# Attention and two expert layers on one core: first scores on direct keys, TensorE's MLP code inside both branches, second expert's weights asked for without the gather

## The chip, the cores and the metric

The kernel runs on one core of a Trainium2 chip. The time is the device time of one execution in microseconds (us). A core has TensorE (PE, matmuls and transposes), VectorE (DVE), ScalarE (ACT), GpSimd (POOL) and SyncE (SP, here only DMA requests). Each engine runs its own program; they meet at semaphores.

## What is computed

```python
scores = scale * q @ k.T + bias          # B=2, H=8, S=768, D=64
keep   = is_global | is_local            # the first 8 keys, and the last 96
a      = softmax(where(keep, scores, -1e9)); x = a @ v
h = x @ w_in; g = max(h, 0) + alpha * min(h, 0); x2 = g @ w_out   # 1536x512, 2048 wide
logits = x2 @ w_gate + modality_bias[modality_id]   # 8 experts, the best one each
out    = gate * (relu(x2 @ w1[e]) @ w2[e])
```

## The kernel before, in words

**Attention.** A pair is two heads, so there are 8 pairs of 768 queries. Queries and keys are turned by TensorE into `q_T` and `k_T` (64 rows of a head by 768). A pair goes in three blocks of two query tiles. For a query tile `t` above 0 the keys are a window of 256: the first 32 keys and the 224 behind column `t*128-96`, which GpSimd copies together into `k_win` (`windows`). For tile 1 that window is the columns 0 to 255 of `k_T` itself. `scores` writes `SB`, VectorE adds the bias and takes the minimum (`t_sc`, `neg_m`), ScalarE takes exponentials (`p_sc`), TensorE turns them (`turn_p`), ScalarE copies (`p_T`), TensorE multiplies with the values (`values`), VectorE normalises (`normalise`), and GpSimd splits the result into a high and a low part (`x_hl`, signals `x_high`, `x_low`).

**Two paths.** The windowed path is only right for small limits. GpSimd works out a flag (`flag_i`, signal `flag_ready`) from the inputs `n_global` and `n_local`, and each engine reads it (`windowed`) and branches with If and Else. The Else path, full attention, doesn't run with these inputs. What follows attention stands behind both paths.

**First pair.** Before the branch TensorE runs `keep_busy(4)`, which multiplies a constant tile, turns the first two tiles of k and q, runs `keep_busy(1)`, and turns the rest (two `turn_in`). ScalarE copies these to `k_T` and `q_T` (signal `turned_out`), and GpSimd builds `k_win`.

**MLP.** Four groups of 384 tokens. In a group, 16 chunks `j` of the width 2048: `up` multiplies 128 columns of `w_in`, `hidden` on VectorE takes the activation and splits it into `h_h` and `h_l`, `down` multiplies with 128 rows of `w_out`. Each product is three matmuls (`thrice`: high by high, high by low, low by high). In the first group the weights come as 32 pieces (two per chunk) through a ring of four buffers, and are split too: the first four by VectorE (`split_ahead`, signals `ahead_high`, `ahead_low`), the rest by ScalarE (high part, `w_high`) and GpSimd (low part, `w_low`). These two start when all of attention is done (`attention_done`, set behind the last `x_low`). Two `up` run inside the end of attention (`up_ahead`). Then come `down(0)`, `down(1)`, a wait for `attention_done`, `up(2)`, `up(3)`, `down(2)`.

**Routing and experts.** After group 3 VectorE and TensorE work out which token goes to which expert and in which place. The experts run over 15 tiles of 128 gathered tokens. GpSimd gathers rows (`gather`) from `x2_scratch`; SyncE loads the weights of the next expert into `stage` in 8 pieces of 512 KB (`load_expert`), ScalarE and VectorE split them into `wts`. TensorE runs `keep_warm`, matmuls whose result is not used, where it would wait.

Of the kernel before, what the change touches and what calls it, by code (L numbers as in the profile page):

```python
# [5 lines left out]
F32 = mybir.dt.float32  # L6
# [15 lines left out]
def bass_attention_moe_kernel(nc: bass.Bass, q, k, v, n_global, n_local, w_in, w_out, alpha,  # L22
# [36 lines left out]
    with ExitStack() as ctx:  # L59
# [67 lines left out]
        v_win = sb("v_win", [P, 2, QT - 1, 2, DH], stack=ld)  # L127
# [27 lines left out]
        k_win = sb("k_win", [P, 2, QT - 1, WIN], stack=fa)  # L155
# [173 lines left out]
        AHEAD = 2  # L329
        order0 = [FC - AHEAD + p for p in range(AHEAD)] + list(range(FC - AHEAD))  # L330

        def low_part(i):

            return (ahead_low, i + 1) if i < 2 * AHEAD else (w_low, i - 2 * AHEAD + 1)

# [13 lines left out]
        def _(sp):  # L349
# [12 lines left out]
            def load_v(n):  # L362
                for i in range(2):
                    sp.dma_start(v_raw[:, n % 2, :, i], pair_of(v, n, i)).then_inc(v_in[n % 2], 16)
                    sp.dma_start(v_win[GL:P, n % 2, :, i], pair_of(v, n, i)[GL:P, 0:QT - 1]).then_inc(v_in[n % 2], 16)
                    sp.dma_start(v_win[0:GL, n % 2, :, i], pair_of(v, n, i)[0:GL, 0:1].broadcast_to([GL, QT - 1, DH])
                                 ).then_inc(v_in[n % 2], 16)
# [65 lines left out]
            for g in range(NG):  # L433
# [6 lines left out]
                if g == GPB - 1:  # L440


                    sp.wait_ge(w_low, 2 * FC - 2 * AHEAD)
                    load_expert(0, 0)
# [3 lines left out]
            sp.wait_ge(x_gathered, 16)  # L448
# [6 lines left out]
        def _(act):  # L455
# [74 lines left out]
            def group(g, first=False, last=False):  # L530
                for j in range(FC):
                    if first and j >= AHEAD:
                        for m in range(2):
# [90 lines left out]
        def _(pool):  # L624
# [37 lines left out]
            pool.tensor_scalar(fl(2), fl(0), float(GL), None, ALU.is_le).then_inc(flag_step, 1)  # L662
            pool.tensor_scalar(fl(3), fl(1), float(LMAX), None, ALU.is_le).then_inc(flag_step, 1)
            flags[0] += 2
            flag(pool.tensor_scalar(fl(4), fl(1), 1.0, None, ALU.is_ge))
            flag(pool.tensor_tensor(fl(5), fl(2), fl(3), ALU.mult))
            flag(pool.tensor_tensor(fl(5), fl(5), fl(4), ALU.mult))
            pool.tensor_copy(flag_i[:], fl(5)).then_inc(flag_ready, 1)

            def windows(n, par, t0, t1, first=False):  # L670

                if t0 == 0:
# [3 lines left out]
                    glob = k_T[:, par:par + 1, 0:GL].broadcast_to([P, QT - 1, GL])  # L676
                    one = ones_gl[:].unsqueeze(1).broadcast_to([P, QT - 1, GL])
                    pool.tensor_tensor(k_win[:, par, :, 0:GL], glob, one, ALU.mult).then_inc(k_win_ready, 1)
                for t in range(max(t0, 1), t1):
                    if first and t == 2:  # L680
                        pool.wait_ge(turned_out, 4)
                    pool.tensor_copy(k_win[:, par, t - 1, GL:WIN], k_T[:, par, t * P - P + GL:t * P + P]
# [30 lines left out]
            pool.wait_ge(attention_done, 1)  # L713
            pool.iota(size[:], [[0, E], [P, NT]], 0, 0, **exact).then_inc(sizes_made, 1)
# [6 lines left out]
            for j in range(2 * AHEAD, 2 * FC):  # L721

                pool.wait_ge(w_high, j - 2 * AHEAD + 1)
                m, o = j % 2 * 2, order0[j // 2]
                pool.tensor_tensor(mlp_w(o, m + 1), ring[:, j % RING], mlp_w(o, m).bitcast(F32), ALU.subtract
                                   ).then_inc(w_low, 1)
# [45 lines left out]
        def _(dve):  # L772
# [60 lines left out]
            def split_ahead(i):  # L833
                dve.wait_ge(ring_in[i], 16)
                w = lambda part: mlp_w(order0[i // 2], i % 2 * 2 + part)
                dve.tensor_copy(w(0), ring[:, i]).then_inc(ahead_high, 1)
                dve.wait_ge(ahead_high, i + 1)
                tt(w(1), ring[:, i], w(0).bitcast(F32), ALU.subtract).then_inc(ahead_low, 1)
# [612 lines left out]
```

## Time and profile before

| | |
|---|---|
| median of 3 runs | 618.58 us (618.49 to 619.17) |
| profiled execution: its time | 619.54 us |
| profiled execution: its span, first to last instruction | 617.7 us |
| TensorE busy | 596.2 us |
| VectorE, ScalarE, GpSimd busy | 325.4, 188.1, 125.1 us |
| mean granted TensorE clock | 0.990 |

Times in the trace count from the start of the span. "Idle before, releaser" is the time in which an engine had nothing to run, and the instruction that ended it. Matmuls overlap, so a row of several ends a little later than its last issue. PEq, DVEq, SPq are the sequencers of the engines: they read branches and registers, and hand instructions on to the engine.

### The profile page before, as it was taken

Reading aid. Unit: us, or ns where it says so; the run is one execution under the profiler, and the core shown is the slowest. Engines: PE = TensorE matmul, PEld = TensorE weight load, DVE = VectorE, ACT = ScalarE, POOL = GpSimd, SP = SyncE. Lnnn points to the kernel's source line nnn. Section 1 sums busy time; section 2 is a strip of 40 time slices with the busy share of each in tenths; the row PEclk is TensorE's granted clock in tenths of the full one; section 3 lists DMA queues with packets and bytes.
Section 4 is the critical chain, followed back from the end, with each engine's and each line's share of the span. In section 5 each row is a group of like instructions: output and inputs, shape, how many; then the busy total and the mean of one; then the engine's idle time right before and its main releaser. Section 6 shows DMA issues by size and latency. Waiting matters only on the chain.

```text
span 617.7 us, 10821 instructions
## 1 busy us (share of the span) xinstructions
PE 596.2 (97%) x3350; PEld 498.0 (81%) x3351; DVE 325.4 (53%) x814; ACT 188.1 (30%) x437; POOL 125.1 (20%) x200
## 2 busy tenths in 40 slices
PE   8999999899999999999999999999999999999996
PEld 4777777788989988899989999877777777777774
DVE  4877787687544464545644577547222228622211
ACT  4988887442010000100000220116222137521121
POOL 5444543996000000000000000010211121211120
PEclk9999999999999999999999999879999999999999
DMA  7865642463010000800010000139311117211110
GB/s 169 182 145 101 145 127 58 133 187 92 1 51 1 1 1 1 314 8 0 0 51 0 0 1 1 51 106 400 125 36 49 34 34 255 72 42 42 34 36 28
DMA packets 76588, 48.09 MB, mean 78 GB/s; under 512 B 54799, under 2 KB 62991, under 8 KB 76560
## 3 DMA queue, kind: packets, MB, share of 16 engines
q1 hardware_dynamic: 72336, 40.03, 22.4%
q0 software_dynamic: 2480, 7.34, 3.6%
q10 hardware_dynamic: 1744, 0.39, 0.3%
q8 instruction: 12, 0.20, 0.1%
q14 instruction: 16, 0.13, 0.1%
HBM read 41.46 MB, written 7.08 MB: 79 GB/s over the span
## 4 chain that ended last, share of the span: by engine, by line
PE 86%; DVE 5%; issue 4%; ACT 2%; DMA 2%; DVEq 1%; SPq 0%; ACTq 0%
PE wide L1160 13%; PE wide L1162 11%; PE wide L1161 11%; PE bank L1160 10%; PE bank L1162 10%; PE bank L1161 10%; PE wide L1148 9%; PE bank L1222 4%; PE wide L1202 3%; PE wide L1327 2%; PE wide L1155 1%; ACT p_sc L501 1%; DMA stage<-in_moe_w 1%; PE bank L1214 1%; DVE h_l L846 1%
## 5 line engine op out<-in xcount | busy, mean ns | idle before, releaser
L843 DVE TENSOR_SCALAR h_act<-bank,alpha_sb 128x384 f32<-128x384 f32 x62 | 38.3, 617 | 109.9 <-PE bank L1162 109.9
L1160 PE MATMUL bank<-x_hl,wts 128*128 (+1 forms) x248 | 85.3, 344 | 0.0
L1162 PE MATMUL bank<-x_hl,wts 128*128 (+1 forms) x248 | 83.5, 337 | 0.0
L1161 PE MATMUL bank<-x_hl,wts 128*128 (+1 forms) x248 | 83.3, 336 | 0.0
L1160 PE MATMUL wide<-wts,h_h 128*128 128x512 f32 x192 | 75.8, 395 | 4.1 <-DVE h_l L846 2.8
L731 POOL DMA_INDIRECT xg<-x_scratch,src_i x16 | 16.7, 1047 | 292.0 <-DVE src_i L1078 256.3
L1162 PE MATMUL wide<-wts,h_l 128*128 128x512 f32 x192 | 75.9, 395 | 0.0
L1161 PE MATMUL wide<-wts,h_h 128*128 128x512 f32 x192 | 75.7, 394 | 0.0
L1160 PE MATMUL wide<-wts,hg_h 128*128 x120 | 51.4, 428 | 5.2 <-DVE hg_l L1114 5.2
L1114 DVE TENSOR_TENSOR hg_l<-wide,hg_h 128x512 fp32r<-128x512 f32 x30 | 20.7, 690 | 64.8 <-ACT hg_h L595 48.9
L1160 PE MATMUL bank<-wts,xg_h 128*128 x120 | 48.7, 406 | 0.5 <-DVE xg_l L1102 0.5
L1160 PEld LDWEIGHTS bank<-x_hl,wts 128*128 128x128 f32 x248 | 46.6, 188 | 1.6
L1161 PEld LDWEIGHTS bank<-x_hl,wts 128*128 128x128 f32 x248 | 46.7, 188 | 1.6
L1162 PE MATMUL wide<-wts,hg_l 128*128 x120 | 47.1, 392 | 0.0
L1162 PE MATMUL bank<-wts,xg_l 128*128 x120 | 46.9, 391 | 0.0
L1160 PEld LDWEIGHTS wide<-wts,h_h 128*128 128x128 f32 x192 | 36.1, 188 | 13.5 <-DVE h_l L846 3.5
L1161 PE MATMUL wide<-wts,hg_h 128*128 x120 | 46.9, 391 | 0.0
L1161 PE MATMUL bank<-wts,xg_h 128*128 x120 | 46.9, 390 | 0.0
L501 ACT ACTIVATE p_sc<-t_sc,neg_m 128x256 f32<-128x256 f32 x96 | 46.4, 488 | 1.4 <-DVE neg_m L892 1.4
L1162 PEld LDWEIGHTS bank<-x_hl,wts 128*128 128x128 f32 x248 | 46.5, 188 | 0.0
L846 DVE TENSOR_TENSOR h_l<-h_act,h_h 128x384 fp32r<-128x384 f32 x64 | 43.5, 680 | 2.2
L1162 PEld LDWEIGHTS wide<-wts,h_l 128*128 128x128 f32 x192 | 36.0, 188 | 7.8
(203 smaller groups left out, 1021.3 us busy)
## 6 DMA issues: line engine op xcount, KB each, us to landing
stage<-in_moe_w SPq DMA_DIRECT2D x32, 512.0 KB, 6.6
ring<-in_moe_w_in SPq DMA_DIRECT2D x16, 256.0 KB, 2.8
ring<-in_moe_w_out SPq DMA_DIRECT2D x16, 256.0 KB, 2.7
v_raw<-in_v SPq DMA_DIRECT2D x16, 192.0 KB, 2.6
x_scratch<-x2row SPq DMA_DIRECT2D x4, 768.0 KB, 3.5
k_raw<-in_k SPq DMA_DIRECT2D x14, 192.0 KB, 3.0
q_raw<-in_q SPq DMA_DIRECT2D x14, 192.0 KB, 3.3
v_win<-in_v SPq DMA_DIRECT2D x16, 120.0 KB, 2.5
```

What stands on the lines that cost most here:

```text
L501: act.activation(p_sc[:, bp, i, a, 0:w], t_sc[:, bp, i, a, 0:w], ACT.Exp, bias=neg_m[:, bp, 2 * i + a:2 * i + a + 1], scale=-1.0, accum_ou ...
L731: pool.indirect_dma_start(xg[:], None, x2_dram, bass.IndirectOffsetOnAxis(ap=src_i[:, t:t + 1], axis=0)).then_inc(x_gathered, 16)
L843: link(ts(h, acc, 0.0, alpha_sb[:, j:j + 1], ALU.min, ALU.mult))
L846: tt(h_l, h, h_h.bitcast(F32), ALU.subtract).then_inc(hT_ready, 1)
L1114: tt(part(hg_l), wide[0][:, u * 512:(u + 1) * 512], part(hg_h).bitcast(F32), ALU.subtract).then_inc(hg_low, 1)
L1148: last = pe.transpose(dst[:, i * P:(i + 1) * P], src, ident[:])
L1160: pe.matmul(acc, lhs[0], rhs[0], start=start, stop=False)
L1161: pe.matmul(acc, lhs[0], rhs[1], start=False, stop=False)
L1162: return pe.matmul(acc, lhs[1], rhs[0], start=False, stop=stop)
L1202: last_ = pe.matmul(SB[:, i, a], q_T[half, par, t * P:(t + 1) * P], keys, start=True, stop=True)
L1222: last_ = pe.matmul(OB[bp][i * DH:i * DH + DH, t % 2 * P:t % 2 * P + P], vals, p_T[:, bp, i, a * WIN + c * P:a * WIN + c * P + P], start=c ...
L1327: last = pe.matmul(wide[1][:, 512 + a * E:512 + (a + 1) * E], x2T_last[a][:, c * P:(c + 1) * P] if last_group else x2T[:, c], wg_sb[:, c], ...
```

## The change

Three parts, and small things with them.

1. **Start.** Query tile 1 takes its keys from `k_T` and its values from `v_raw`; `k_win` and `v_win` lose their first window. The flag's computation has four instructions, not seven. TensorE has `keep_busy(3)` at first. The first `scores` stand ahead of the turning of the rest (`turn_rest`), which moved behind the branch, and the scaling of the rest of q went from ScalarE to VectorE (`queries_rest`).
2. **Branch.** TensorE's whole program after attention is a function `after_attention` that is written out at the end of the windowed path and again at the end of the Else path. In the first group its order is `down(0)`, `up(2)`, `down(1)`, `up(3)`, `down(2)`; `up(2)` and `up(3)` wait for the normalised blocks whose banks they take, and not for `attention_done`. VectorE splits five pieces ahead (`PIECES`), not four; ScalarE and GpSimd start with the sixth. GpSimd makes `size` and `ahead` (tables for routing) after the weights, not before.
3. **Experts.** SyncE asks for the second expert's weights without the wait for the first gather.

```diff
+        PIECES = 2 * AHEAD + 1
-            sp.wait_ge(x_gathered, 16)
             with sp.Fori(1, E) as o:
...
             act.mul(q_T[:, 0, 0:256], TB[0][:, 256:512], SCORE).then_inc(turned_out, 1)
+            flag = windowed(act)
             act.wait_ge(turned_in, 2)
             act.copy(k_T[:, 0, 256:S], TB[1]).then_inc(turned_out, 1)
-            act.wait_ge(turned_in, 3)
-            act.mul(q_T[:, 0, 256:S], TB[0], SCORE).then_inc(turned_out, 1)
-            with act.If(windowed(act) == 1):
+            with act.If(flag == 1):
...
-            pool.tensor_scalar(fl(2), fl(0), float(GL), None, ALU.is_le).then_inc(flag_step, 1)
-            pool.tensor_scalar(fl(3), fl(1), float(LMAX), None, ALU.is_le).then_inc(flag_step, 1)
-            flags[0] += 2
-            flag(pool.tensor_scalar(fl(4), fl(1), 1.0, None, ALU.is_ge))
-            flag(pool.tensor_tensor(fl(5), fl(2), fl(3), ALU.mult))
-            flag(pool.tensor_tensor(fl(5), fl(5), fl(4), ALU.mult))
-            pool.tensor_copy(flag_i[:], fl(5)).then_inc(flag_ready, 1)
+            flag(pool.tensor_scalar(fl(2), fl(0), float(GL), None, ALU.is_le))
+            flag(pool.tensor_scalar(fl(3), fl(1), float(LMAX), fl(2), ALU.is_le, ALU.mult))
+            pool.tensor_scalar(flag_i[:], fl(1), 1.0, fl(3), ALU.is_ge, ALU.mult).then_inc(flag_ready, 1)
...
+            def queries_rest():
+
+                dve.wait_ge(turned_in, 3)
+                dve.wait_ge(turned_out, 4)
+                ts(q_T[:, 0, 256:S], TB[0], SCORE, None, ALU.mult).then_inc(turned_out, 1)
...
                 normalise(BLOCKS * NP - 2, 0)
+                split_ahead(2 * AHEAD)
                 normalise(BLOCKS * NP - 1, 1)
                 hidden_ahead(1)
...
-            keep_busy(4)
+            keep_busy(3)
...
+                        if first and j < AHEAD:
+
+                            if windowed_path:
+                                pe.wait_ge(att_done, BLOCKS * NP + 1 + j)
+                            nxt(AHEAD + j)
...
-                            keys = k_win[half, par, t - 1] if t else k_T[half, par, 0:WIN]
+                            keys = k_win[half, par, t - 2] if t > 1 else k_T[half, par, 0:WIN]
...
+                        if first and not u:
+                            turn_rest()
...
                 up_ahead(1, range(DC // 2, DC))
+                after_attention(True)
             with pe.Else():
+                turn_rest()
```

TensorE's program at the start, before; the matmuls from `ident` are the turnings, those from `warm` are `keep_busy`, those with `q_T` the scores.

```order
L1155 MATMUL wide<-warm 128x512 x4
L1148 MATMUL wide<-ident,k_raw 128x128 x2
L1148 MATMUL wide<-ident,q_raw 128x128 x2
L1155 MATMUL wide<-warm 128x512
L1148 MATMUL wide<-ident,k_raw 128x128 x4
L1148 MATMUL wide<-ident,q_raw 128x128 x4
...
L1196 COMPARE_AND_BRANCH
L1202 MATMUL wide<-k_win,q_T 128x256 x2
L1202 MATMUL wide<-k_T,q_T 128x256 x2
```

The same place of TensorE's program now.

```order
L1161 MATMUL wide<-warm 128x512 x3
L1154 MATMUL wide<-ident,k_raw 128x128 x2
L1154 MATMUL wide<-ident,q_raw 128x128 x2
L1161 MATMUL wide<-warm 128x512
L303 TENSOR_LOAD flag_i
L303 ISA x2
L1354 COMPARE_AND_BRANCH
L1360 MATMUL wide<-k_T,q_T 128x256 x4
L1154 MATMUL wide<-ident,k_raw 128x128 x4
L1154 MATMUL wide<-ident,q_raw 128x128 x4
```

The eight turnings moved from ahead of the flag's reading to behind the first scores, and these read no `k_win`.

TensorE's program from the last `up` of attention into the MLP, before; rows with `wts,h_h` are a `down`, rows with `bank<-x_hl` an `up`.

```order
L1162 MATMUL wide<-x_hl,wts 128x384
L1258 UNCONDITIONAL_BRANCH
L1160 MATMUL wide<-wts,h_h 128x512 [waits hT_ready,ahead_low,x2_copied]
...
L1160 MATMUL wide<-wts,h_h 128x512 [waits hT_ready,ahead_low]
...
L1160 MATMUL bank<-x_hl,wts 128x384 [waits hT_ready,w_low,attention_done]
...
L1160 MATMUL bank<-x_hl,wts 128x384 [waits hT_ready,w_low]
...
L1160 MATMUL wide<-wts,h_h 128x512 [waits hT_ready,w_low]
```

The same place now.

```order
L1168 MATMUL wide<-x_hl,wts 128x384
L1166 MATMUL wide<-wts,h_h 128x512 [waits hT_ready,ahead_low,x2_copied]
...
L1166 MATMUL bank<-x_hl,wts 128x384 [waits hT_ready,ahead_low,att_done]
...
L1166 MATMUL wide<-wts,h_h 128x512 [waits hT_ready,ahead_low]
...
L1166 MATMUL bank<-x_hl,wts 128x384 [waits hT_ready,w_low,att_done]
...
L1166 MATMUL wide<-wts,h_h 128x512 [waits hT_ready,w_low]
```

The branch between the two is gone (the Else path with its branch stands elsewhere), and each `up` now has a `down` ahead of it and behind it.

## Rows read from the trace of the kernel before

**Rows 1.** The page, part 1: busy time of the engines.

```profile
PE 596.2 (97%) x3350; PEld 498.0 (81%) x3351; DVE 325.4 (53%) x814; ACT 188.1 (30%) x437; POOL 125.1 (20%) x200
```

**Rows 2.** The timeline of the first 14 us: start, us, engine, line, operation [idle before].

```profile
1.50 6.74 PE L1155 MATMUL wide<-warm 128*128 128x512 f32 x8 [1.50 <-DVE warm L782]
...
6.82 0.49 POOL L666 TENSOR_TENSOR flag_p<-flag_p 128x1 f32<-128x1 f32 x1
...
7.97 0.58 POOL L668 CAST flag_i<-flag_p 128x1 int32<-128x1 f32 x1
...
8.54 0.63 DVE L830 TENSOR_SCALAR bias_t<-distw 128x384 f32<-128x384 f32 x2
...
10.02 0.58 ACT L468 COPY k_T<-wide 128x512 f32<-128x512 f32 x1 [0.64 <-PE wide L1148]
...
10.58 0.70 PE L1202 MATMUL wide<-k_win,q_T 64*128 64x256 f32 x4 [0.16 <-issue]
10.66 1.31 POOL L682 COPY k_win<-k_T 128x224 f32<-128x224 f32 x4 [0.37 <-ACT k_T L468]
...
11.75 0.42 DVE L892 CUSTOM_DVE_ANT_0 t_sc<-wide,bias_t 128x256 f32<-128x256 f32 x1 [2.58 <-PE wide L1202]
...
13.10 1.13 PE L1202 MATMUL wide<-k_win,q_T 64*128 64x256 f32 x8 [1.38 <-DVE neg_m L892]
...
20.19 0.68 DVE L859 TENSOR_SCALAR q_T<-wide 128x512 f32<-128x512 f32 x1
```

**Rows 3.** TensorE's sequencer at L303 (flag read): durations ns min/median/max, first and last start.

```profile
L303 PEldq TENSOR_LOAD <-flag_i x1: 489/489/489, 9.4 to 9.4; - x1
```

**Rows 4.** TensorE's sequencer at L1196 between 100 and 112 us: the taken branch.

```profile
L1196 PEldq COMPARE_BRANCH  x1: 3487/3487/3487, 106.0 to 106.0; - x1
```

**Rows 5.** The chain of waits from 104 to 113 us: start, us, what.

```profile
108.25 1.36 issue
```

**Rows 6.** The timeline around attention's end, VectorE, GpSimd and TensorE.

```profile
100.71 0.77 DVE L838 TENSOR_TENSOR wts<-ring,wts 128x512 fp32r<-128x512 f32 x1
...
107.46 0.42 DVE L879 TENSOR_TENSOR xf<-bank,o_T 128x256 f32<-128x256 f32 x1 [1.32 <-ACT o_T L486]
...
110.15 6.56 POOL L725 TENSOR_TENSOR wts<-ring,wts 128x512 fp32r<-128x512 f32 x5
...
116.10 0.62 DVE L843 TENSOR_SCALAR h_act<-bank,alpha_sb 128x384 f32<-128x384 f32 x1 [5.54 <-PE bank L1162]
...
117.74 1.52 DVE L846 TENSOR_TENSOR h_l<-h_act,h_h 128x384 fp32r<-128x384 f32 x1
...
119.40 0.47 PE L1160 MATMUL wide<-wts,h_h 128*128 128x512 f32 x1 [1.26 <-DVE h_l L846]
...
120.41 1.46 DVE L845 CAST h_h<-h_act 128x384 fp32r<-128x384 f32 x1
```

**Rows 7.** Waits of SyncE's queue from 400 to 420 us: us in total, times, longest.

```profile
SPq L449 <- DMA xg<-x_scratch,src_i: 2.2, 1, 2.2
```

**Rows 8.** The chain of waits at the first expert tile.

```profile
406.06 4.00 DMA xg<-x_scratch,src_i
...
412.49 6.32 DMA stage<-in_moe_w
```

**Rows 9.** The timeline in the first expert tile.

```profile
418.92 1.05 ACT L568 CAST wts<-stage 128x1024 f32 x1 [0.31 <-DMA stage<-in_moe_w]
...
422.31 0.50 PE L1160 MATMUL wide<-wts,hg_h 128*128 x1 [0.71 <-DVE hg_l L1114]
```

**Rows 10.** Stretches: busy of each engine, PEclk (granted clock), DMA share, GB/s.

```profile
12.00:14.00 2.00, 0.90 (x8) 0.76 (x8) 0.95 (x8) 1.51 (x7) 0.00 (x0) 1.00 0.62 141
...
409.00:412.00 3.00, 3.00 (x8) 2.39 (x9) 0.18 (x1) 0.00 (x0) 0.00 (x0) 0.50 0.08 23
```

**Rows 11.** The sequencers at L59, the program's end: durations, first and last start.

```profile
L59 PEldq DRAIN  x1: 8/8/8, 613.1 to 613.1; - x1
L59 POOLq DRAIN  x1: 4001/4001/4001, 613.5 to 613.5; - x1
```

More of the change, by code:

```diff
@@ L154, in bass_attention_moe_kernel @@
         k_T = sb("k_T", [P, 2, S], stack=fa)
-        k_win = sb("k_win", [P, 2, QT - 1, WIN], stack=fa)
+        k_win = sb("k_win", [P, 2, QT - 2, WIN], stack=fa)
         bias_t = sb("bias_t", [P, H, 2, WIN], stack=fa)
@@ L950, in _ @@
                 dve.wait_ge(attention_done, 1)
-                for i in range(2 * AHEAD):
+                for i in range(PIECES):
                     split_ahead(i)
@@ L1220, in values @@
                             for i in range(2):
-                                vals = v_win[:, par, t - 1, i] if t and c == 0 else v_raw[:, par, t, i]
+                                vals = v_win[:, par, t - 2, i] if t > 1 and c == 0 else v_raw[:, par, c if t == 1 else t, i]
                                 last_ = pe.matmul(OB[bp][i * DH:i * DH + DH, t % 2 * P:t % 2 * P + P], vals,
@@ L1235, in pair @@
                         scores(u, par)
+                        if first and not u:
+                            turn_rest()
                         if u == 2:
@@ L1315, in turn_row @@
-            def turn_row(g, a):
-                if isinstance(g, int) and g == NG - 1 and a == 1:
-                    pe.wait_ge(x2_middle, 1)
-                else:
-                    pe.wait_ge(x2_copied, 2 * g + (3 if a < 2 else 4))
-                turn(wide[2][:, a % 2 * 512:a % 2 * 512 + 512], [x2row[:, a, c * P:(c + 1) * P] for c in range(DC)],
-                     x2_turned)
-            def logits(g, a, last_group=False):
-                pe.wait_ge(x2T_ready, g * GT + a + 1)
-                for c in range(DC):
-                    last = pe.matmul(wide[1][:, 512 + a * E:512 + (a + 1) * E], x2T_last[a][:, c * P:(c + 1) * P] if last_group else x2T[:, c], wg_sb[:, c],
-                                     start=c == 0, stop=c == DC - 1)
-                last.then_inc(logits_ready, 1)
@@ L1331, in count_experts @@
-            def count_experts(g):
-                pe.wait_ge(hot_ready, g + 1)
-                hots = eh[:, bass.ds(g * GT, GT)].rearrange("p a e -> p (a e)")
-                for m, w in enumerate((tri_r, ones_r)):
-                    last = pe.matmul(wide[1][:, 512 + (m + 1) * GT * E:512 + (m + 2) * GT * E], w[:], hots,
-                                     start=True, stop=True)
-                last.then_inc(ranks_ready, 1)
-            group(0, first=True)
-            with pe.Fori(1, NG) as g:
-                group(g)
@@ L1343, in keep_warm @@
-            def keep_warm(n):
-                for _ in range(n):
-                    pe.matmul(banks[1][:], mlp_w(FC - 1, 0)[:, 0:P], mlp_w(FC - 1, 1), start=True, stop=True)
-            keep_warm(4)
-            turn_row(NG - 1, 0)
-            turn_row(NG - 1, 1)
-            keep_warm(2)
-            logits(NG - 1, 0, last_group=True)
-            turn_row(NG - 1, 2)
-            logits(NG - 1, 1, last_group=True)
-            logits(NG - 1, 2, last_group=True)
-            keep_warm(5)
-            count_experts(NG - 1)
@@ L1357, in _ @@
-            keep_warm(18)
-            assert N <= 4096
-            pe.wait_ge(lo_ready, 2)
-            pe.wait_ge(hi_ready, 1)
-            for i in range(NT):
-                last = pe.matmul(wide[1][:, 512:512 + 2 * NW], lo_hot[:, i], hi_val[:, i].rearrange("p m s -> p (m s)"),
-                                 start=i == 0, stop=i == NT - 1)
-            last.then_inc(slots_ready, 1)
-            pe.wait_ge(hi_ready, 2)
-            for i in range(NT):
-                last = pe.matmul(wide[0][:, 0:NW], lo_hot[:, i].bitcast(F32), hi_gate[:, i],
-                                 start=i == 0, stop=i == NT - 1)
```

253 lines of the change are left out of this document (152 added, 101 removed).

## The prediction

> **What bounds the kernel now.** I read the page first: TensorE is busy for 97% of the span [rows 1], so only two things can shorten the span: TensorE's own work, or its idle places. The change takes one of the start's constant matmuls away and no other work of TensorE. So I went down TensorE's timeline for gaps. In the whole span there are few of more than 0.3 us: 1.38 us ahead of the second scores at 13.10 [rows 2], 1.36 us called "issue" behind attention [rows 5], 1.26 us ahead of the `down` at 119.40 [rows 6], 0.71 us in the first expert tile [rows 9], and the start itself, where TensorE multiplies constants until 8.24 (1.50 + 6.74) and real scores begin at 10.58 [rows 2]. The change touches each of these. Where TensorE had no gap, a faster other engine gives nothing.
>
> **Start.** Before: scores at 10.58, VectorE's first `t_sc` at 11.75, second scores at 13.10 [rows 2]. I follow what gates these now.
> - The first turning. `keep_busy(4)` is 8 halves in 6.74 us, 0.85 each [rows 2]; one matmul less is 1.7 us. The turning, and ScalarE's copies behind it, can be 1.7 us earlier.
> - The flag. It was ready at 7.97 + 0.58 = 8.55. Its last links are 0.57 apart (6.82 to 7.97 is two) [rows 2], and two or three of them are gone: ready at about 7.4.
> - The read. It was hidden behind the turning; now it is on the path. TensorE's sequencer began it at 9.4 [rows 3] and scores began at 10.58, so it costs 1.2 us: scores at 7.4 + 1.2 = 8.6. They need no `k_win` now.
> - VectorE's `t_sc` came 1.17 after the scores' start (11.75 - 10.58) [rows 2]: 9.8. Its own work ahead, `bias_t`, ends at 8.54 + 0.63 = 9.2 [rows 2], and it reads its flag behind that: not later.
> - Second scores. They came 1.35 after `t_sc` began (13.10 - 11.75) [rows 2], that is 11.15 now. But VectorE puts the rest of q in between: 0.68 us for 512 columns [rows 2], so 11.8. GpSimd's way is as long: turning begins when scores end (8.6 + 1.15), takes about 0.5 to the first four tiles, ScalarE copies for 0.58, GpSimd copies two windows at 1.31 / 4 = 0.33 each [rows 2]: 11.6.
>
> So second scores start at 11.8, not 13.10: **1.3 us**. Behind them TensorE ran without a gap, so all of attention moves by this. Bounds: 0.7 if the flag's links cost no less than before in sum of two (8.0), 1.9 if second scores follow `t_sc` as the first do. The smaller `v_win`, and five `k_win` instructions a pair and not six, lie on SyncE's and GpSimd's side of attention, where TensorE doesn't wait for them: nothing.
>
> **Behind attention.** The last `up` ends at 108.25, and the first `down` starts 1.36 us later, waiting for nothing [rows 5]. TensorE's sequencer stood at one taken branch from 106.0 for 3.49 us [rows 4]: it ends at 109.5, just ahead of the `down` at 109.61. Matmuls already handed on hid the first 2.2 us of it. Written out behind attention, the `down` needs no branch: 1.36 us.
>
> The Trainium skill says of this (Runtime: NRT & Kernel Launch, Instruction fetch mechanics) that a taken branch to a target outside the prefetched pages forces a fetch by DMA before execution can go on; the 3.49 us agree with it. By the same rule the branch that the change puts behind the last expert tile costs as much.
>
> What that branch costs from rows: TensorE reaches the end at 613.1, GpSimd's drain ends at 613.5 + 4.0 = 617.5 [rows 11]. With 3.49 us [rows 4] TensorE is there at 616.6, still 0.9 us ahead: nothing.
>
> Next, the order. From 109.61 TensorE does two `down` and `up(2)` until 116.10, where `hidden(2)` starts, then `up(3)` until 119.40 - 1.26 = 118.14 [rows 6]. An `up` is about 2.05, a `down` 2.2. `hidden(2)` took until 117.74 + 1.52 = 119.26, and `down(2)` had to wait for it. Now, in the times of before: `down(0)` 108.25, `up(2)` 110.45, `down(1)` 112.5, `up(3)` 114.7, `down(2)` 116.8. `hidden(2)` starts at 112.55 and takes 3.2 us, or 4.25 if `h_h` is the slow kind too (1.46 [rows 6], where the first took 0.36): 115.7 to 116.8. `down(2)` finds it done, or waits 0.1 at most. The weights are there: `up(2)` takes the fifth piece, split by VectorE. A split is 0.77 and a copy that is shorter [rows 6], under 1.5, in VectorE's idle 1.32 ahead of 107.46 [rows 6]; what sticks out is covered, since `hidden(1)` waits for `up` until 108.25 anyway. `up(3)` takes the second piece of GpSimd, 110.0 + 2 x 1.31 (6.56 / 5) = 112.6 [rows 6], 2 us early. `down(2)` then starts at 116.85 instead of 119.40: **2.5 us** with the branch. Bounds: 1.36 if the whole wait of 1.26 comes back in another form, 2.6. The tables that GpSimd now makes last (under 1 us) are needed only in routing, behind the last group.
>
> The skill states (GPSIMD Engine Reference, Specifications) that GpSimd shares its way to SBUF with VectorE where VectorE has two SBUF inputs. That speaks against this part, since GpSimd splits without a pause while `hidden(2)` runs. The 1.52 us of `h_l` agree with it.
>
> **Experts.** SyncE waited 2.2 us for the gather [rows 7]; all requests for the second expert come 2.2 us earlier. In the first tile the third piece landed at 412.49 + 6.32 = 418.8 [rows 8] and would now at 416.6. ScalarE took it at 418.92 after an idle 0.31 [rows 9]: it was busy before that, so only 0.31 can be won. TensorE's wait of 0.71 [rows 9] shrinks by that: **0.3 us**. Bounds: 0.7, the whole wait; and a loss of 0.6 if the more crowded queues bring the second gather later than its turning. The first gather lands at 406.06 + 4.00 = 410.06 [rows 8]; the first request would come at about 409.0 and needs over a microsecond to move data, so they hardly meet.
>
> **Sum.** 1.3 + 2.5 + 0.3 = 4.1 us. The span of 617.7 becomes 613.6, the profiled time of 619.54 becomes 615.4, and the median of 618.58, which lies 0.96 below that profiled time, becomes 614.5.
>
> **Rivals.**
> - *The start gives nothing.* First scores come early, but second scores stay at 13.1 because ScalarE, VectorE or GpSimd reach them late. For: three engines meet there within 0.2 us, and each link is an estimate. Against: each would have to lose 1.3 us. The sum is 2.8: 615.8 us.
> - *The wait moves to the next `down`.* GpSimd's unbroken splitting makes `hidden(2)` and `hidden(3)` slower than 4.25 us, and `down(2)` waits 1.2 again. For: slow `h_l` and `h_h` [rows 6]. Against: `hidden` has 4.25 us between its `up` and its `down` now. The sum is 2.9: 615.7 us.
> - *The branch part doesn't do it.* The gap at 108.25 is one of reading on to new code, not of jumping, and stays. Against: the sequencer's row is that of the branch [rows 4]. The sum is 2.75, and less if both stay: 615.8 us.
> - *The weights collide with the second gather*, and TensorE waits 0.6 for it: no 0.3, but -0.6; 3.2 in sum: 615.4 us.
> - *Slower.* The start has one constant matmul less and an idle place between the first scores with their turning (ending 10.6) and 11.8. If the granted clock falls to its lower level there, every microsecond of TensorE's work at this level gives half, so 4.1 us of lost work, 8.2 us at the lower level, cancel the gain; with 12 us the time is 618.58 - 4.1 + 6 = 620.5. The trace shows such a level later (0.50 from 409 to 412). Against: before, an idle 1.38 us [rows 2] left the clock at 1.00 from 12 to 14 [rows 10], and the new idle place is 1.2 us.
>
> **How the numbers follow.** The forecast 0.60, within about 0.7 us of 614.5; start gives nothing 0.12; wait moves 0.09; branch gap stays 0.06; collision 0.07; slower 0.03; something that I don't see, mostly no change, 0.03. The predicted time is the forecast's. The single failures end at 615.4 to 615.8 and two together near 617; the upper bounds together give 5.2 us, 613.4. For 8 in 10 I take 613.5 to 616.4. What a measurement of this kernel can tell from no change is 0.2%, 1.24 us: faster than 617.3. Every case but the last two is: 0.93 faster, 0.04 same, 0.03 slower.
>
> **What would show it.** In the changed kernel: first scores near 8.6 and second near 11.8; no gap between the last `up` of attention and the first `down`, and none above 0.2 ahead of `down(2)`; that `down(2)` 3.8 us earlier than 119.40; TensorE's wait in the first expert tile near 0.4; a taken branch of over 3 us of TensorE's sequencer at the very end, with GpSimd's drain still last. Wrong would be: second scores behind 12.4, a `hidden(2)` longer than 4.3 us, the second gather landing behind its turning, or a granted clock below 1.00 in the first 100 us.

## The result and the profile after

The changed kernel takes 616.48 us (median of 20 runs, 614.57 to 618.12), the kernel before on the same chip 619.11 us (20 runs, 617.54 to 621.62). The medians lie 2.6 us apart, the means (616.34 and 619.23) 2.9. The ratio is 0.9953, with a 95% interval of 0.9942 to 0.9964: 2.9 us faster, between 2.2 and 3.6, where 4.1 were forecast. The profiled execution took 617.07 us with a span of 615.3 us, against 617.7 before: 2.4 us less. The time of one execution moves by about 2 us either way in both kernels, so that two profiles alone do not settle a tenth of a microsecond, and the total of a single run says nothing about a part of the change.

The page's busy times hardly change. TensorE lost 1.1 us and VectorE gained 3.0 [rows 1]:

```profile
PE 595.1 (97%) x3348; PEld 497.9 (81%) x3349; DVE 328.4 (53%) x817; ACT 186.9 (30%) x435; POOL 120.1 (20%) x188
```

So the gain is in TensorE's idle places. The timeline of the first 13 us, in the order of [rows 2]:

```profile
1.50 4.88 PE L1161 MATMUL wide<-warm 128*128 128x512 f32 x6 [1.50 <-DVE warm L778]
...
6.83 0.49 POOL L663 TENSOR_SCALAR flag_i<-flag_p 128x1 int32<-128x1 f32 x1
...
8.40 1.13 PE L1360 MATMUL wide<-k_T,q_T 64*128 64x256 f32 x8 [0.38 <-issue]
...
9.57 0.42 DVE L894 CUSTOM_DVE_ANT_0 t_sc<-wide,bias_t 128x256 f32<-128x256 f32 x1 [0.37 <-PE wide L1360]
...
10.80 1.31 POOL L677 COPY k_win<-k_T 128x224 f32<-128x224 f32 x4 [2.09 <-ACT k_T L469]
10.85 0.69 DVE L851 TENSOR_SCALAR q_T<-wide 128x512 f32<-128x512 f32 x1
...
11.59 1.13 PE L1360 MATMUL wide<-k_win,q_T 64*128 64x256 f32 x8 [1.04 <-DVE q_T L851]
```

The flag is ready at 7.32, TensorE starts scores at 8.40, and the second scores start at 11.59 in place of 13.10. What ends the wait ahead of them is VectorE's scaling of q, as the forecast had it, and GpSimd's windows came within 0.1 us of it (10.80 plus two copies of 0.33).

TensorE and VectorE around attention's end, beside [rows 6]:

```profile
106.57 0.39 PE L1166 MATMUL wide<-wts,h_h 128*128 128x512 f32 x1
...
111.35 0.62 DVE L839 TENSOR_SCALAR h_act<-bank,alpha_sb 128x384 f32<-128x384 f32 x1 [2.39 <-PE bank L1168]
...
112.59 1.50 DVE L841 CAST h_h<-h_act 128x384 fp32r<-128x384 f32 x1
114.12 1.53 DVE L842 TENSOR_TENSOR h_l<-h_act,h_h 128x384 fp32r<-128x384 f32 x1
...
115.80 0.47 PE L1166 MATMUL wide<-wts,h_h 128*128 128x512 f32 x1 [0.69 <-DVE h_l L842]
```

The first `down` has no idle time in brackets: the gap of [rows 5] is gone. `down(2)` starts at 115.80, 3.60 earlier than in [rows 6], but it still waits 0.69 for `h_l`. VectorE was late with `hidden(2)`: the chain of waits puts 2.79 us ahead of it down to VectorE itself, and its sequencer stood behind its own branch over the Else code just before.

```profile
108.48 2.79 issue
111.28 0.02 DVEq L838
111.30 0.05 issue
111.35 0.63 DVE h_act L839
```

```profile
L853 DVEq COMPARE_BRANCH  x1: 63/63/63, 108.4 to 108.4; - x1
```

Routing to the first expert tile, TensorE and then GpSimd's gather:

```profile
400.28 1.52 PE L1290 MATMUL wide<-hi_val,lo_hot 128*128 128x40 f32 x12 [1.59 <-DVE hi_val L1076]
401.64 5.29 PE L1295 MATMUL wide<-hi_gate,lo_hot 128*128 128x20 f32 x24
406.76 3.33 PE L1270 MATMUL bank<-wts 128*128 128x512 f32 x7
409.89 1.06 PE L1154 MATMUL wide<-ident,xg 128*128 128x128 f32 x4
...
419.60 0.50 PE L1166 MATMUL wide<-wts,hg_h 128*128 x1 [0.29 <-DVE hg_l L1120]
```

```profile
402.32 1.22 POOL L727 DMA_INDIRECT xg<-x_scratch,src_i  x1 [255.46 <-DVE src_i L1084]
```

The 24 slot matmuls took 5.29 us. The same rows of the kernel before show why this matters:

```profile
404.06 1.49 PE L1365 MATMUL wide<-hi_val,lo_hot 128*128 128x40 f32 x12 [0.62 <-DVE hi_val L1070]
405.39 3.82 PE L1370 MATMUL wide<-hi_gate,lo_hot 128*128 128x20 f32 x24
409.04 3.33 PE L1345 MATMUL bank<-wts 128*128 128x512 f32 x7
412.17 1.05 PE L1148 MATMUL wide<-ident,xg 128*128 128x128 f32 x4
```

TensorE reached the slot matmuls 3.78 us earlier than before, and the first turning only 2.28 us earlier. The stretches around them, before and then after (columns as in [rows 10]):

```profile
398.00:402.00 4.00, 4.00 (x16) 3.28 (x15) 3.24 (x16) 0.00 (x0) 0.00 (x0) 0.73 0.00 0
402.00:406.00 4.00, 3.38 (x25) 2.83 (x23) 3.00 (x15) 0.00 (x0) 0.00 (x0) 1.00 0.01 4
```

```profile
398.00:402.00 4.00, 2.41 (x18) 1.98 (x17) 3.00 (x13) 0.00 (x0) 0.00 (x0) 0.95 0.00 0
402.00:406.00 4.00, 4.00 (x21) 4.00 (x20) 2.41 (x14) 0.00 (x0) 1.22 (x1) 0.50 0.21 66
```

Before, the clock was down (0.73) while the filler `keep_warm(18)` ran, and back at 1.00 (2.4 GHz) for most of the slot matmuls. After, TensorE ran the filler at full clock, stood idle for 1.59 us, and ran the 24 slot matmuls at 0.50 (1.2 GHz). The filler's own length costs nothing here: from the start of these 18 matmuls to the slot matmuls it is 5.94 us in both kernels (398.12 to 404.06, 394.34 to 400.28), since VectorE's `hi_val` ends the wait.

The ends of the program, beside [rows 11]: TensorE's branch over the Else code takes 3462 ns from 610.5, it drains at 614.0, and GpSimd's drain is still last.

```profile
L59 POOLq DRAIN  x1: 4231/4231/4231, 610.8 to 610.8; - x1
...
L59 PEldq DRAIN  x1: 73/73/73, 614.0 to 614.0; - x1
```

All in one ledger, each line the start of a step in the two profiled executions:

| | before | after | gain so far |
|---|---|---|---|
| second scores | 13.10 | 11.59 | 1.51 |
| `hidden(1)` | 108.29 | 106.77 | 1.52 |
| `down(2)` | 119.40 | 115.80 | 3.60 |
| first slot matmul | 404.06 | 400.28 | 3.78 |
| first turning of gathered rows | 412.17 | 409.89 | 2.28 |
| waited `down` in the first tile | 422.31 | 419.60 | 2.71 |
| span | 617.7 | 615.3 | 2.4 |

### The profile page after: what moved, and what is told of

It reads as the page before. It is cut to its first block, busy times and chain, and to the rows that moved or that the text cites. A ratio compares the mean times of both kernels' runs of the same rounds, so it can differ in the third digit from the quotient of the medians.

```text
span 615.3 us, 10801 instructions
## 1 busy us (share of the span) xinstructions
PE 595.1 (97%) x3348; PEld 497.9 (81%) x3349; DVE 328.4 (53%) x817; ACT 186.9 (30%) x435; POOL 120.1 (20%) x188
## 4 chain that ended last, share of the span: by engine, by line
PE 87%; DVE 6%; issue 4%; ACT 2%; DVEq 1%; ACTq 0%
PE wide L1166 12%; PE wide L1168 11%; PE wide L1167 11%; PE bank L1166 11%; PE bank L1168 10%; PE bank L1167 10%; PE wide L1154 9%; PE bank L1380 4%; PE wide L1360 3%; PE wide L1252 2%; ACT p_sc L500 1%; PE bank L1270 1%; PE wide L1161 1%; DVE h_act L839 1%; DVE h_l L842 1%
```

## The experiments

Twelve more runs were made. Five of them took one part alone into the kernel before. The first four, and e5, e8, e9 and e12, are single executions: what counts in them is the rows of the trace, not the total.

**The start alone** (`e1_start`): all of part 1, no line of parts 2 and 3.

```diff
-            keep_busy(4)
+            keep_busy(3)
...
-            with act.If(windowed(act) == 1):
+            with act.If(flag == 1):
...
+                        if first and not u:
+                            turn_rest()
```

> Only the start's part of the change, put into the kernel before. If the parts add up, second scores begin at 11.6 us as in the whole change, the last up of attention ends 1.5 us earlier than before (at 106.7 and not 108.25), and the gaps of 1.36 us behind it and 1.26 us ahead of down(2) stay as they were. Rival: the start's gain is taken back inside attention by the engines that now have other phases, and the last up ends later than 107.3. The clock theory for the stage of routing (TensorE's granted clock falls at a place that shifts from execution to execution) expects that the stretch from the first slot matmul to the first expert matmul lasts anything from 10.9 us (kernel before) to 12.4 us (changed kernel), whatever is changed before it.

It took 618.36 us in one run beside one of 621.31 of the kernel before, with a span of 616.6. Scores came at 8.49 and 11.69. `hidden(1)` started at 106.87, the gap behind attention was 1.53, and `down(2)` came at 117.58 after a wait of 0.66. The wait of 0.66 is not the 1.26 that was expected: `h_h` and `h_l` of `hidden(2)` took 0.73 and 0.56 here. The gain at the start is kept up to attention's end: against the forecast's execution second scores came 1.41 us earlier and `hidden(1)` 1.42. That settles one rival: the start does give its time. The granted clock was 1.00 from 8 to 105 us, and from 8 to 100 us in the changed kernel.

**The branch alone** (`e2_branch`, and once more as `e12_branch_again`): the code behind attention is written at the end of both paths, in the old order.

```diff
                 up_ahead(1, range(DC // 2, DC))
+                after_attention()
             with pe.Else():
...
+                after_attention()
```

> Only TensorE's program written out at both paths' ends, in the kernel before. If the gap behind attention is the taken branch, it is gone: the first down begins at 108.3 us and not at 109.6, a taken branch of about 3.5 us stands at TensorE's end instead, and down(2) begins 1.3 us earlier, at 118.1, with its wait of 1.26 us unchanged. Rival: the gap is one of reading on to new code, and 1 us or more of it stays behind the last up.

> The second look at the kernel before with TensorE's program written out behind both paths and nothing else. The first look gave 10.53 us from the start of hidden(1) to the waited down of chunk 2, hardly less than the 10.35 to 11.11 of the three kernels with the branch. Theory: the branch's 1.4 us come back as a wait for hidden(2), in each execution: 10.2 to 10.7 us again, with a wait of 1.3 to 2.0 us ahead of down(2). Rival: the first look was an unlucky one, and the branch alone is worth its gap: about 9.3 us.

The first took 620.78 us (before: 621.31; span 619.0), the second 619.0 (before: median 619.35; span 617.1). In both the gap was gone; the first `down` came 0.20 us ahead of `hidden(1)`, where the kernel before has it 1.32 behind. But the next `down` now waited for `hidden(1)`, and `down(2)` waited 1.68 and 1.39 for `hidden(2)`. TensorE in the second:

```profile
107.44 0.39 PE L1160 MATMUL wide<-wts,h_h 128*128 128x512 f32 x1
...
110.08 0.47 PE L1160 MATMUL wide<-wts,h_h 128*128 128x512 f32 x1 [0.39 <-DVE h_l L846]
```

From the start of `hidden(1)` to `down(2)` these two took 10.53 and 10.34 us, against 10.35 to 11.11 with the branch. A gap that every profile with the branch shows at 1.4 to 1.6 us gave back about 0.3, and even that is less than the 0.76 by which the kernels with the branch differ among themselves.

**The order alone** (`e3_order`): the new order, five pieces, the waits for `att_done`, GpSimd's tables later, and the branch as before.

```diff
+        PIECES = 2 * AHEAD + 1
...
-                    if first and j == AHEAD - 1:
+                    if first and j < AHEAD:
                         pe.wait_ge(attention_done, 1)
-                        nxt(AHEAD)
+                        nxt(AHEAD + j)
```

(This one keeps `attention_done` where the change waits for the blocks.)

> Only the other order of the first group (up(2) between the two first downs), the fifth piece split by VectorE and the tables made behind the weights, in the kernel before; the branch stays, and up(2) waits for attention_done, which is set before that place is reached. The gap behind attention stays 1.36 us. The wait ahead of down(2) was 1.26 us in the kernel before and 0.69 us in the changed one; if hidden(2) alone sets it, by its slow copy and slow subtraction of 1.5 us each, it is 0.7 us here too and down(2) begins at 118.8. Rival: the wait of the changed kernel came from the branch's removal (weights or VectorE not ready so early), and here it is below 0.2.

It took 619.73 us (before: 621.31), span 617.9. The gap stayed at 1.39, the wait ahead of `down(2)` was 0.31, and `hidden(1)` to `down(2)` took 10.28. So neither the expected 0.7 came nor the rival's wait below 0.2.

**The early weights alone** (`e4_experts`):

```diff
-            sp.wait_ge(x_gathered, 16)
```

> Only the wait for the first gather removed ahead of the second expert's weights, in the kernel before. The first request comes 3.95 - 2.2 = 1.75 us behind order_i's cast and not 3.95; TensorE's wait in the first expert tile is 0.3 to 0.4 us and not 0.71. The second gather takes 6 to 7 us to land, and its turning isn't late. If the clock theory holds, the time from the first slot matmul to the first expert matmul is between 10.9 and 12.4 us, unrelated to this edit; if the earlier requests are what slowed this stage in the changed kernel, it is 12.4 us here as well.

It took 618.9 us (before: 621.31), span 617.1. TensorE's wait in the first tile was 0.28, in place of 0.71. That does not show a gain of the early weights: with the gather's wait kept, `e1_start`, `e2_branch`, `e3_order` and `e9_before_again` show 0.28 to 0.35 as well, and only the forecast's execution and `e12_branch_again` 0.71 and 0.78. Its trace holds something else. VectorE and GpSimd at `hidden(2)`:

```profile
116.90 0.36 DVE L844 CAST h_h<-h_act 128x384 fp32r<-128x384 f32 x1
117.29 0.56 DVE L845 TENSOR_TENSOR h_l<-h_act,h_h 128x384 fp32r<-128x384 f32 x1
...
117.64 6.81 POOL L724 TENSOR_TENSOR wts<-ring,wts 128x512 fp32r<-128x512 f32 x5 [1.58 <-ACT wts L534]
```

GpSimd had nothing to split for 1.58 us, until 117.64; both instructions began in that time, and `h_h` took 0.36 and `h_l` 0.56. In the changed kernel, where GpSimd splits without a pause of over 0.3 us from 108.61 to 146.1, the same two took 1.50 and 1.53.

The next three change one thing in the changed kernel, and a fourth changes nothing.

**The gather's wait put back** (`e5_wait_back`): the line of `e4_experts`, restored.

> The changed kernel with the wait for the first gather put back ahead of the second expert's weights. If the third part is worth what was forecast, TensorE's wait in the first expert tile is 0.6 to 0.7 us again (0.29 in the changed kernel); the rival, that the wait was short there because TensorE itself came late at the lower clock, expects it below 0.4 here too, whenever the first expert matmul comes 12 us or more behind the first slot matmul. It is also one more look at the place behind attention: the time from hidden(1)'s start to down(2) was 9.03 us in the changed kernel and 10.3 to 11.1 in four kernels with the old order or the branch; 9.0 to 9.3 here if this is the two parts' joint effect and not chance.

617.54 us (before: 619.82), span 615.7. SyncE's first request went out at 408.16 instead of 405.23, and TensorE noticed nothing: its wait in the first tile was 0.28, with and without.

```profile
420.03 0.49 PE L1167 MATMUL wide<-wts,hg_h 128*128 x1 [0.28 <-DVE hg_l L1121]
```

**More filler ahead of the slot matmuls** (`e6_warm24`): `keep_warm(18)` becomes `keep_warm(24)`.

> The changed kernel with 24 matmuls without use ahead of the slot matmuls and not 18, so that the idle 1.59 us there is filled (six more at 0.24 us are 1.4 us). Theory one: that idle place is what lets TensorE's granted clock fall during the slot matmuls; then these 24 small ones take 3.6 us and not 5.1, and the time from the first slot matmul to the first expert matmul is 11 us, 1.4 us less than in the changed kernel. Rival: the clock falls because the slot matmuls themselves are small, at a place that shifts between executions; then it falls here too and the time is 12 to 12.5 us, total unchanged.

616.76 us median of 5 (614.76 to 617.69), ratio 0.9939, interval 0.9918 to 0.9961; span 615.2. The idle 1.59 us was filled, and the clock fell inside the filler (0.60 from 394 to 398). The 24 slot matmuls took 3.72, not 5.29, but the slot stage began 1.2 us later, counted from group 3's end (14.23 against 13.00), because now the filler and not VectorE ended last. So the run does not show that the idle place makes the clock fall: the clock fell without it, only earlier. From group 3's end to the waited `down` it took 31.87 us, against 32.32, 32.07 and 32.29 in the three kernels that have this stretch as in the changed kernel.

**Less filler ahead of the first turning** (`e7_fewer7`):

```diff
-            keep_warm(7)
+            keep_warm(1)
```

> The changed kernel with one and not seven matmuls without use behind the slot matmuls. The first gather lands at 406.2 us, the slot matmuls end at 406.9, and the seven end at 410.0 at the lower clock. If TensorE's own filler sets the first expert tile's start in this kernel, the turning of the gathered rows starts 2.7 to 2.9 us earlier and the total falls by 2 to 2.9 us against the changed kernel, some of it given back as a wait for the second expert's weights in the first tile (0.7 us or more). Rival: the gather sets it, as the chain of waits of the kernel before had it, and removing the filler gives less than 0.5 us; or the clock stays low for longer into the expert tiles and takes it back.

614.93 us median of 6 (614.45 to 616.04), ratio 0.9925, interval 0.9908 to 0.9942; span 613.1. This is the fastest version of the study. The seven matmuls are never read and ran at 0.50. The gather was done at about 406.2 in the changed kernel, and the turning came at 409.89, because the filler stood in front of it. With one matmul it came at 407.11, as the gather landed (402.9 plus 4.2):

```profile
407.11 1.11 PE L1154 MATMUL wide<-ident,xg 128*128 128x128 f32 x4
...
417.43 0.49 PE L1166 MATMUL wide<-wts,hg_h 128*128 x1 [0.67 <-DVE hg_l L1120]
```

**The changed kernel again** (`e8_after_again`).

> The changed kernel once more, unaltered. If the place where the granted clock falls is chance from execution to execution, the time from the first slot matmul to the first expert matmul differs from 12.4 us by up to 1.5 us, and so does the total, while second scores stay at 11.6 to 11.7 and hidden(1) to down(2) at 9.0 to 9.3 us. If the changed kernel brings that stage into a fixed bad place, it is 12.2 to 12.6 us again.

617.12 us (before: 619.82), span 615.3: scores at 8.54 and 11.74, a wait of 0.69 ahead of `down(2)` at 115.97, the slot matmuls behind an idle 1.59 again, 5.04 us long, and 0.28 in the first tile. Everything of the changed kernel that this text builds on came back.

Three more ask what had been luck in the forecast's own execution, and what the early weights are worth when TensorE comes earlier.

**The kernel before again** (`e9_before_again`).

> The kernel before, unaltered: which of its numbers were those of one execution only. My theory: three of them were. Second scores at 12.4 to 13.1 us (three other kernels with this start gave 12.45 to 12.90). From the start of hidden(1) to the waited down of chunk 2 about 10.4 to 11.1 us (11.11 in the execution that the forecast used, 10.71 and 10.35 in two kernels with the same order), with a wait of 0.3 to 1.3. From group 3's end (first keep_warm(4)) to the waited down in the first expert tile 31.5 to 32.1 us (31.52 in that execution). Rival: these numbers are the kernel's own and come back within 0.1 us: 13.10, 11.11, 31.52.

624.13 us, where 19 other executions beside it had a median of 619.35 and reached from 618.05 to 623.06; span 622.3. Second scores came at 13.08, and group 3's end to the first expert matmul took 24.24 us (24.16 in the forecast's execution). But `hidden(1)` to `down(2)` took 14.09 us, where I had named 10.4 to 11.1, and the rival 11.11. TensorE's rows, and the stretches that follow the gap:

```profile
109.86 0.65 PE L1160 MATMUL wide<-wts,h_h 128*128 128x512 f32 x1 [1.62 <-issue]
...
122.37 0.47 PE L1160 MATMUL wide<-wts,h_h 128*128 128x512 f32 x1 [2.37 <-DVE h_l L846]
```

```profile
106.00:108.00 2.00, 2.00 (x22) 1.75 (x22) 0.55 (x2) 0.37 (x1) 1.19 (x3) 1.00 0.04 8
108.00:110.00 2.00, 0.38 (x3) 0.17 (x2) 1.62 (x4) 0.68 (x2) 1.71 (x7) 1.00 0.01 4
110.00:112.00 2.00, 2.00 (x5) 1.55 (x6) 0.54 (x1) 1.50 (x3) 2.00 (x3) 0.50 0.05 12
112.00:114.00 2.00, 2.00 (x7) 1.60 (x6) 0.00 (x0) 0.00 (x0) 2.00 (x2) 0.65 0.51 138
114.00:116.00 2.00, 2.00 (x10) 1.66 (x10) 0.00 (x0) 0.81 (x2) 2.00 (x3) 1.00 0.73 205
```

Behind the branch's gap the granted clock fell to 0.50 and a matmul of 512 columns came every 0.43 us where it is 0.23 otherwise. The wait of 2.37 that followed did it once more (0.50 from 124 to 126). Group 3 ended 4.5 us later than in the forecast's execution. Of six profiles that have the gap one shows this; of the eight that do not, none. That is too few to show that the gap brings it about. It is also rare: of 53 timed executions of the kernel before, only this one and another (623.06) took over 623 us.

**Less filler, and the gather's wait put back** (`e10_fewer7_wait`): `e7_fewer7` and `e5_wait_back` together.

> The changed kernel with keep_warm(1) in place of keep_warm(7) ahead of the first turning, and SyncE's wait for the gather put back. Theory: in the changed kernel the early requests were worth nothing only because TensorE came late to the first tile; here TensorE comes 2.5 us earlier (first expert matmul about 410.0), the third piece of weights would land at about 412.5 + 6.3 - 2.6 = 416.2 or later, and TensorE's wait in the first tile, 0.67 us with the requests early, becomes 1.5 to 2.5 us: the time is 1 to 2 us above the same kernel without the wait (ratio to before 0.994 to 0.996, where that one had 0.9925). Rival: the gather's wait is never worth anything; the wait stays at 0.7 us and the ratio at 0.992 to 0.993.

617.46 us median of 10 (616.60 to 618.92), ratio 0.9967, interval 0.9949 to 0.9985; span 617.1. That is 2.5 us slower than the same kernel without the wait. ScalarE and then TensorE in the first tile:

```profile
412.15 1.05 ACT L568 CAST wts<-stage 128x1024 f32 x1 [3.58 <-DMA stage<-in_moe_w]
...
416.40 1.05 ACT L568 CAST wts<-stage 128x1024 f32 x1 [1.47 <-DMA stage<-in_moe_w]
...
419.79 0.79 PE L1167 MATMUL wide<-wts,hg_h 128*128 x1 [2.33 <-DVE hg_l L1121]
```

The wait is 2.33 where `e7_fewer7` had 0.67, and the clock fell behind it too (0.50 from 420 to 422, where `e7_fewer7` had 1.00).

**Less filler in the kernel before** (`e11_before_fewer7`): the edit of `e7_fewer7` alone.

> The kernel before with keep_warm(1) in place of keep_warm(7), gather's wait kept. Theory: in the kernel before, the first gather landed at 410.06 and the turning began at 412.17, so the filler held TensorE for about 2 us; without it the turning begins at about 410.2, but the weights, asked for behind the gather, land at 418.8 as before, so that the wait in the first tile grows from 0.71 to about 2.5 us and the time moves by 0 to -0.5 us: ratio 0.999 to 1.000. If so, the change's third part is what makes shorter filler pay. Rival: filler alone is the loss, and before gains the same 2 us as the changed kernel does: ratio 0.996 to 0.997.

620.30 us median of 10 (617.79 to 622.67), ratio 1.0002, interval 0.9979 to 1.0025; span 618.8. The first expert matmul came 22.43 us behind group 3's end, not 24.16, and then the weights were late: the first wait for them was 3.66 us on ScalarE, and TensorE's row reads

```profile
422.26 0.49 PE L1160 MATMUL wide<-wts,hg_h 128*128 x1 [1.80 <-DVE hg_l L1114]
```

So the filler costs the kernel before nothing, since its weights come late, and the early weights give the changed kernel nothing, since its filler comes first. Each hides the other. Done together they are worth about 2 us, by the ratios 1.7 and 2.6: 0.9925 against 0.9953 of the changed kernel and 0.9967 of `e10_fewer7_wait`.

## Why the prediction was right, and where its terms were off

The direction held. The measured 616.48 us is 0.08 above the range's end of 616.4 as it was written; but the kernel before had moved too, from the 618.58 that the forecast used to 619.11, and the ratio of 0.9953 on 618.58 gives 615.7, inside. The sum was 4.1 us, the measurement 2.9 (2.6 by the medians). The start and the order behind attention did what was said and were taken too large; the third part, the early weights, gave nothing. Term by term:

**Start, 1.3.** Nearly every number came: scores at 8.6 (8.40), `t_sc` at 9.8 (9.57), second scores at 11.8 (11.59), and VectorE's scaling of q on the path. Against the forecast's own execution it gave 1.51. What the forecast could not see in one execution is that 13.10 was near the late end. Seven profiles with the old start had their second scores at 12.45, 12.46, 12.46, 12.69, 12.90, 13.08 and 13.10 (mean 12.73), seven with the new one between 11.59 and 11.74 (mean 11.68). The term is 1.05. The scatter is that of the constant matmuls in the old start: the first eight halves took 6.02 to 6.74 us. In the new one they are off the path, and the flag sets first scores at 8.40 to 8.55 in all seven.

**Behind attention, 2.5.** Measured 2.1 (3.60 - 1.51). The gap went, as said. `down(2)` was to find `hidden(2)` done or wait 0.1 at most, and waited 0.69. `hidden(2)` itself took 4.30 us (111.35 to 115.65), as the upper figure had it, 4.25. What failed is the step "`hidden(2)` starts at 112.55", 4.3 behind the first `down`. It started 4.78 behind it: `down(0)` and `up(2)` took 4.18 us (106.57 to 110.75), as reckoned, and then 0.60 passed until VectorE began, where the kernel before had 0.20 (its `up(2)` was through at 115.90). What the forecast did not have is VectorE's own branch. It removed the branch of TensorE and left VectorE's, which stands behind `hidden(1)`. The sequencer reached it at 108.4, the trace shows nothing more of it until 111.28, and `hidden(2)` began at 111.35. In 13 of the 14 profiles, whatever TensorE did, the next row of VectorE's sequencer comes 2.8 to 3.2 us behind this branch (`e9_before_again`, with TensorE at the low clock, has 3.8). In the eight profiles without both edits `up(2)` ends later than that, and `hidden(2)` began 0.20 behind it in each; with both edits `up(2)` is through first, and it began 0.59 to 0.89 behind it in all six. Without this, `hidden(2)` would begin 0.4 us earlier and the wait would be near 0.3; that is an estimate from the 0.20 and the 0.60, and no run took VectorE's branch away. Against the usual execution the term is smaller again. From `hidden(1)` to `down(2)`, in us:

| | profiled kernels | us |
|---|---|---|
| neither | before, e1, e4, e11 | 11.11, 10.71, 10.35, 10.81 |
| branch written out | e2, e12 | 10.53, 10.34 |
| order | e3 | 10.28 |
| both | after, e5, e6, e7, e8, e10 | 9.03, 9.04, 9.02, 9.02, 9.03, 9.02 |

(e9 with its fallen clock, 14.09, is left out.) By the means branch and order give 0.3 and 0.5 alone and 1.7 together. The first row alone spreads over 0.76 us and the order has one profile, so the 0.3 and the 0.5 are rough; the six with both edits lie within 0.02 us of each other, clear of all the rest. The two were not to be added up, and the forecast did not: its sum ran through the new order without the gap, and that part of the working holds. Its list of bounds, though, took 1.36 for the branch if the order gave nothing, and the runs showed 0.3.

The rival "the wait moves to the next `down`" is half true: 0.69 of its 1.2, and about 0.4 of that by VectorE's branch and not by its reason. GpSimd's splitting does make `h_h` and `h_l` slow, by the rows of `e4_experts` and of the changed kernel. The Trainium skill (GPSIMD Engine Reference, Specifications) has GpSimd share its SBUF interfaces with VectorE for instructions with two SBUF inputs or in a 2-port mode. `h_l` has two inputs; `h_h` has one, so the text of the prediction, which named the first kind alone, left out half: 1.50 instead of 0.36 us is the larger slowdown of the two. The traces do not show whether `h_h` ran in such a mode.

The rival "one of reading on to new code" is out: with the code written out the first `down` had no idle time in any of eight profiles. That fits the Trainium skill (Runtime: NRT & Kernel Launch, Instruction fetch mechanics), by which a taken branch out of the prefetched code waits for a fetch; TensorE's branch, moved to the program's end, took 3462 ns there.

**Experts, 0.3.** In the profile it came as said: the wait of 0.71 became 0.29. But the reason was wrong. With the wait for the gather put back the wait in the tile is 0.28 just the same (`e5_wait_back`). It is shorter because TensorE came to the tile later, as measured from the gather (turning 3.7 us behind it, not 2.1), and that was paid ahead of the tile. The term of 0.3 is therefore 0 in this kernel; with a shorter filler the same part gives 2.5 us. That the forecast's number came is luck.

**What no term had: routing.** Between the first slot matmul and the first turning the changed kernel took 9.61 us, the forecast's execution 8.11. The forecast's sum lets a gain of 3.8 us go through all that follows. It does not: the gain arrived at 400.28, and 1.5 of it was spent by 409.89 in slot matmuls at 1.2 GHz. The forecast had no term for this stage. Its list of TensorE's gaps over 0.3 us, of which it says that the change touches each, was not whole: the same trace has 0.62 us ahead of the slot matmuls, 0.46 ahead of the first expert matmul, and 0.60 and 1.08 us in later tiles.

That the change brought this about is not shown, and the traces speak against it. From group 3's end to the first expert matmul seven profiles of the kernel before and of parts alone show 24.0 to 26.0 us (mean 24.88), the changed kernel and its two siblings 25.40, 25.12 and 25.38. That looks like a loss of 0.4. But the stretch from group 3's end to the last slot matmul can be compared in more profiles, since the edits of `e7_fewer7` and `e10_fewer7_wait` to TensorE's program come behind it: the changed kernel, `e5_wait_back`, `e8_after_again` and these two show 18.8 to 19.5 us, mean 19.20, and the eight with the kernel before or one part 18.1 to 20.3, mean 19.09. That is 0.1 us, far inside the scatter. The granted clock fell in this stage in all 14 profiles. What differs is where the fall meets TensorE: in filler, which VectorE outlasts, or in work. The forecast's own execution was one of the two shortest.

Made with the usual values the sum is 1.05 + 1.7 + 0 = 2.75 us, and 2.65 with the 0.1 of routing. The measured 2.9 (2.2 to 3.6) and 2.6 agree with it.

The rival on the other side had the clock fall behind a new idle place at the start. It did not, at 1.04 us of idle. `e9_before_again` shows that such a fall can happen, in one execution of the kernel before, behind attention.

## What to carry to other kernels

A gap on the busiest engine is worth what the next wait lets through: here 1.4 us of branch gave some 0.3 alone, since the other engine was as late, and 1.7 with the order that gives that engine its time. When a branch is taken out of one engine's program, look for the same branch in the programs of the others. Look for pairs that hide each other, such as late weights behind a filler that holds the engine, and try them together; here each alone showed nothing. And take a term's size from several profiles where a wait depends on the moment, since one execution had the late start, the long wait and the lucky clock at once. The same goes for a number that comes true: the wait of 0.29 in the first tile did, for another reason.

## What was not expected of the hardware

- A taken branch of TensorE took 3.49 us in the middle of the program and 3.46 at its end, of which 1.36 to 1.62 us stood free behind attention.
- VectorE's record of its own branch over Else code is 63 ns long, but the next row of its sequencer comes 2.8 to 3.2 us later in 13 of 14 profiles. The length of the branch's row alone would hide this.
- The same idle place (1.36 to 1.62 us) left the granted clock at 1.00 in five profiles and was followed by 0.50 in the sixth. In routing it fell in all 14: behind an idle 1.59 us in the changed kernel and its two siblings, and inside the filler, with TensorE busy, in the kernel before and in `e6_warm24`. With an idle of 1.04 us at the start of the changed kernel it stayed at 1.00.
- The first constant matmuls took 0.85 us a half at first and 0.43 later; when they changed over set the old start's scatter of 0.6 us. The profile's 1.00 for this stretch is no measurement: the trace's record of the clock begins only where they change over (at 7.66 us before, 5.65 after, 4.44 in `e1_start`).
- A cast of 384 columns on VectorE took 0.36 us with GpSimd idle and 1.50 with GpSimd splitting; the subtraction behind it 0.56 and 1.53.
